# A three-stage attention and expert kernel: where the first pair's logits, the keys' low part, the rounding of x and one weight split stand in their engines' queues

### What does this kernel compute?

```python
# attention: 16 (batch, head) pairs of q, k, v, each 768 x 64; 16 cluster centroids per head
q_assign = argmax(q_n @ c_n.T);  k_assign = argmax(k_n @ c_n.T)      # normalised rows
scores = where(q_assign == k_assign, q @ k.T / 8, -1e9)
attn = exp(scores - max) / sum
x = attn @ v                                       # 1536 x 512 after joining heads
# rational MLP, 512 -> 2048 -> 512
h = x @ w_in;  g = (a0 + a1 h + a2 h^2 + a3 h^3) / (1 + |b0||h| + |b1| h^2)
x = g @ w_out
# 8 experts, 512 -> 1024 -> 512, with gates from 8 rounds of row and column scaling
out = sum_e P[:, e] * (relu(x @ w1[e]) @ w2[e])
```

### What does the change do?

Six edits, all in the attention stage.

- The key logits of pair 1 leave step 0 of pair 0 and stand ahead of it, behind the first two tiles' scores and a wait for `mask_rows`. In both logits of pair 1 a matmul of 384 columns is put ahead of each odd tile, three each, into bank 5 or 6, whose result nobody reads. `keep_clock(9)` becomes `keep_clock(11)`.
- `keys_lo` waits for the one-hot of its pair; the first `values` waits for pair 0's.
- `win_piece` of step 3 moves to step 6.
- `x_hi` and `x_lo` of pair m leave steps 10 and 11 of pair m+1 for step 1 of pair m+2; for pair 6 they stand at step 11 of pair 7, on ScalarE behind the probabilities' copy.
- On ScalarE and GpSimd pairs 0 and 1 are written out and the loop runs over pairs 2 to 6.

```diff
-                with eng.Fori(1, NP - 1) as it:
+                for pair in range(opening):
+                    for s in range(2 * QT):
+                        emit(pair, s, True, True)
+                with eng.Fori(opening, NP - 1) as it:
...
+            def keep_clock_on_scores(bank, n):
+                for _ in range(n):
+                    pe.matmul(ps[:, bank, 0:HS], Q1[:, 0, 0:P].bitcast(F32R), K1[:, 0, 0:HS].bitcast(F32R), start=True, stop=True)
...
+                    if isinstance(m, int) and m == 1 and t % 2:
+                        keep_clock_on_scores((5, 6)[which], 1)
...
-                if nxt and s in (0, 1):
+                if nxt and s in (0, 1) and not (isinstance(pair, int) and pair == 0 and s == 0):
                     logits(pair + 1, s)
...
-            keep_clock(9)
+            keep_clock(11)
...
             scores(0, 0, 1, 0)
+            pe.wait_ge(mask_rows, 2)
+            logits(1, 0)
             steps(emit, first_hidden)(pe)
...
-                if s == 10 and current and not (isinstance(pair, int) and pair == 0):
-                    x_hi(pair - 1)
+                if s == 1 and current and not (isinstance(pair, int) and pair < 2):
+                    x_hi(pair - 2)
...
+                if s == 11 and current and not nxt:
+                    x_hi(pair - 1)
...
-            steps(emit, first_reads)(act)
+            steps(emit, first_reads, opening=2)(act)
...
-                if s in (3, 8):
+                if s == 1 and not (isinstance(pair, int) and pair < 2):
+                    x_lo(pair - 2)
+                if s in (6, 8):
                     win_piece(pair * 2 + s // 8, s // 8, pair)
                 if nxt and s == 2:
                     rank(pair + 1)
                 if nxt and s == 4:
+                    pool.wait_ge(onehot_done, pair + 2)
+                    carry_wait()
                     keys_lo(pair + 1)
...
-                if s == 11 and started:
+                if s == 11 and not nxt:
                     x_lo(pair - 1)
...
+            pool.wait_ge(onehot_done, 1)
             values(0, 0, 0)
-            steps(emit)(pool)
+            steps(emit, opening=2)(pool)
```

More of the change, by code:

```diff
@@ L250, in build, with steps @@
         block = ctx.enter_context(nc.Block())
-        def steps(emit, tail=lambda t: None):
+        def steps(emit, tail=lambda t: None, opening=1):
             def run(eng):
-                for s in range(2 * QT):
-                    emit(0, s, True, True)
-                with eng.Fori(1, NP - 1) as it:
+                for pair in range(opening):
+                    for s in range(2 * QT):
+                        emit(pair, s, True, True)
+                with eng.Fori(opening, NP - 1) as it:
                     for s in range(2 * QT):
```

### What did one profiled run look like?

How to read it: one execution, slowest core, us unless ns; L and a number is a source line. 1 busy time by engine, 2 the same in 40 slices (tenths; PEclk the granted TensorE clock), 3 DMA queues, 4 the chain that set the end, 5 groups by cost and what they waited for, 6 DMA issues and landing times.

```text
span 1553.8 us, 25053 instructions
## 1 busy us (share of the span) xinstructions
PE 1530.8 (99%) x8297; PEld 1420.5 (91%) x8297; DVE 1050.2 (68%) x1828; ACT 582.2 (37%) x1219; POOL 558.4 (36%) x402
## 2 busy tenths in 40 slices
PE   8999999999999999999999999999999999999999
PEld 8989888999999998998989889989999999999997
DVE  6888887999888855456556555656565656565655
ACT  5888888878777520121111111111111111111111
POOL 3455653010000313984252342442433434425320
PEclk8999999999999999999999999999999999999999
DMA  4777674200000100110110110101101101011002
GB/s 113 174 187 173 158 184 124 92 1 1 1 1 14 55 15 14 42 41 28 41 55 14 42 41 28 41 14 41 41 27 41 41 27 42 13 41 55 13 14 81
DMA packets 74722, 84.28 MB, mean 54 GB/s; under 512 B 6768, under 2 KB 53008, under 8 KB 74640
## 3 DMA queue, kind: packets, MB, share of 16 engines
q1 hardware_dynamic: 74640, 83.33, 19.3%
HBM read 54.65 MB, written 3.19 MB: 37 GB/s over the span
## 4 chain that ended last, share of the span: by engine, by line
PE 86%; SPq 5%; DVE 2%; issue 2%; POOL 2%; DMA 1%; ACT 1%; POOLq 0%; ACTq 0%; DVEq 0%
PE ps L778 11%; PE ps L779 11%; PE ps L780 11%; PE ps L671 9%; PE ps L670 9%; PE ps L669 9%; PE ps L706 3%; PE ps L707 3%; PE ps L708 3%; PE ps L624 3%; PE ps L626 3%; PE ps L625 3%; SPq L379 3%; PE ps L597 2%; PE ps L581 2%
## 5 line engine op out<-in xcount | busy, mean ns | idle before, releaser
L1342 DVE SCALAR_TENSOR_TENSOR acc<-ps,gate,acc 128x512 f32<-128x512 f32 x372 | 278.9, 750 | 186.6 <-PE ps L780 186.6
L778 PE MATMUL ps<-w2h,hh 128*128 128x512 f32 x768 | 299.2, 390 | 1.5 <-DVE acc L1339 1.5
L780 PE MATMUL ps<-w2h,hl 128*128 128x512 f32 x768 | 299.2, 390 | 0.0
L779 PE MATMUL ps<-w2l,hh 128*128 128x512 f32 x768 | 299.2, 390 | 0.0
L997 ACT ACTIVATE hh<-ps 128x384 fp32r<-128x384 f32 x256 | 119.4, 490 | 371.4 <-PE ps L671 210.6
L1305 DVE SCALAR_TENSOR_TENSOR hl<-ps,hh 128x384 fp32r<-128x384 f32 x256 | 141.5, 553 | 96.4 <-ACT hh L997 90.3
L1035 ACT ACTIVATE p1s<-ps 128x384 f32<-128x384 f32 x56 | 27.5, 492 | 452.9 <-PE ps L671 452.9
L780 PEld LDWEIGHTS ps<-w2h,hl 128*128 128x128 f32 x768 | 144.2, 188 | 30.2
L778 PEld LDWEIGHTS ps<-w2h,hh 128*128 128x128 f32 x768 | 144.2, 188 | 29.8 <-DVE acc L1339 1.9
L779 PEld LDWEIGHTS ps<-w2l,hh 128*128 128x128 f32 x768 | 144.2, 188 | 28.0
L671 PE MATMUL ps<-XTh,w1l 128*128 128x384 f32 x448 | 150.8, 337 | 0.0
(11 more groups left out here) (171 smaller groups left out, 3416.6 us busy)
## 6 DMA issues: line engine op xcount, KB each, us to landing
raw<-in_w SPq DMA_DIRECT2D x64, 256.0 KB, 3.3
raw<-in_w SPq DMA_DIRECT2D x32, 512.0 KB, 3.6
K<-KH SPq DMA_DIRECT2D x30, 192.0 KB, 4.3
Q<-QH SPq DMA_DIRECT2D x30, 192.0 KB, 4.8
win_raw<-in_w_in SPq DMA_DIRECT2D x16, 256.0 KB, 3.8
Kraw<-in_kT SPq DMA_DIRECT2D x8, 384.0 KB, 3.1
Qraw<-in_qT SPq DMA_DIRECT2D x8, 384.0 KB, 4.1
vraw<-in_v SPq DMA_DIRECT2D x8, 384.0 KB, 3.2
```

What stands on the lines that cost most here:

```text
L778: pe.matmul(o, lh, w2h[b][:, fh, :], start=(fh == 0), stop=False)
L779: pe.matmul(o, lh, w2l[b][:, fh, :], start=False, stop=False)
L780: last = pe.matmul(o, ll, w2h[b][:, fh, :], start=False, stop=(fh == 1))
L1342: dve.scalar_tensor_tensor(out=acc[:, tt, :], in0=y, scalar=g, in1=acc[:, tt, :], op0=ALU.mult, op1=ALU.add).then_inc(y_added, 1)
```

### How fast was the old version?

| | us |
|---|---|
| median of three runs | 1554.94 (1552.2 to 1556.8) |
| profiled execution, device time | 1555.65 |
| its span in the trace | 1553.8 |
| TensorE busy in it | 1530.8 (99%) |
| VectorE, ScalarE, GpSimd busy | 1050.2, 582.2, 558.4 |
| 0 to 266 us: TensorE busy | 249.66 |
| 266 to 1554 us: TensorE busy | 1281.12 |

### Faster or slower?

Run time went down by 0.52%.

| kernel | median of its runs | runs | profiled execution, its span | ratio to before, 95% interval |
|---|---|---|---|---|
| before | 1555.55 us (1552.2 to 1556.8) | 6 | 1555.65, 1553.8 | |
| after | 1547.49 us (1544.72 to 1549.23) | 6 | 1548.05, 1546.1 | 0.9948 [0.9933, 0.9962] |

The changed kernel is 8.1 us faster. The forecast was 1553.2, no measurable change, with a range that ended at 1547.5. The time lies 0.01 us outside its low edge; what was off is the size of the gain, 8.1 us instead of 1.7.

What follows compares the result with a forecast made beforehand. TensorE was taken to bound the kernel, each attention pair set by the cycle through copied rows. Terms 3.5 - 1.1 - 2.0 + 0.6 + 0.7 = 1.7 us won gave 1553.95, less 0.7 for the profiled execution 1553.2; range 1547.5 to 1557.5.

Steps and rivals of the forecast that it cites:

- So each pair is a cycle: rows arrive, logits, one-hot, KL, values, SyncE, rows.: Attention loop over head pairs: this chain of waits was taken to set each pair's 31.29 us.
- A pair is then 31.7 us where it was 31.29: 0.4 lost in each of five pairs, 2.0: Attention loop: KL waiting for the one-hot was to lengthen the rows-to-rows cycle, losing 2.0 us in all.
- That doesn't make KL earlier, since KL now stands behind the one-hot: GpSimd in each pair: moving the weight split from ahead of KL was taken to bring KL no time.
- (c): Rival, attention loop: slower because the hand-over through the one-hot costs more; 0.5 us cancels the gain, 0.75 gives 1557; 13%.
- x, 0.6 + 0.7: Step 10, pair 6 and last pair: moving the rounding of x to step 1 wins back 0.6 and 0.7 us.
- Where TensorE waited for rows that was hidden: Step 10: the 0.83 us rounding of x was taken to show only twice, elsewhere covered by the wait for rows.
- The start, 3.5: Start of the attention stage: filled idle time and full clock from 21 to 31 us win 3.5 us, bounds -0.5 and 4.0.
- (a): Rival, step 10: rows stop being the bound as SyncE's run shortens; 1546 at best, 1549 for half; 20%.
- (b): Rival, start: the clock falls to half level anyway, the 3.5 us becomes 0, time 1556.8; 13%.
- (d): Rival, each pair: contention moves to VectorE's sums beside GpSimd's QL, 0 to 0.4 us in pairs now free, 1554; 4%.

Runs made afterwards that it cites:

- after_load_late: Changed kernel with each pair's second weight load issued behind the copies of the next pair's rows instead of ahead; 1545.66 us, ratio to before 0.9942.
- before_keys_wait: Kernel before with only the change's second part: KL waits for the one-hot and the weight split moves to step 6; 1551.75 us, ratio 0.9988.
- ql_behind_sums: Changed kernel with one wait more: GpSimd's QL starts only after VectorE's sums; 1548.87 us, ratio to before 0.9957.
- split_only: Kernel before with only the weight split moved from step 3 to step 6, no added wait for KL; 1551.36 us, ratio 0.9972.
- free_nostart: Changed kernel without the keys' wait for the one-hot and without TensorE's edits at the start; 1543.98 us, ratio to before 0.9929.
- no_start: Changed kernel with TensorE's start as it was before, ScalarE and GpSimd as changed; 1547.68 us, ratio to before 0.9951.
- x_only: Kernel before with only the rounding of x moved to step 1, its low part on GpSimd following; 1553.55 us, ratio 0.9992.

### Why was the prediction wrong?

**What bounds the kernel.** "So each pair is a cycle: rows arrive, logits, one-hot, KL, values, SyncE, rows." In the kernel before the one-hot is no link of it: KL started at 94.17, before the one-hot of 94.04 was done, and what it had waited for was the weight split, which had waited 0.42 us for its piece. That KL's start and the one-hot's undisturbed end both lie 15.2 us behind the rows (94.17 - 78.92 = 15.25 and the prediction's 15.22) is a coincidence that hid this. The cycle through the split is real but was one of three things within 0.8 us of one another. With the copies at 11.67 it closes in about 15.2 + 3.9 + 11.7 = 30.8 us (an estimate from these rows), and the kernel's second trace needs 31.56 without one wait for rows. The others are the one-hot held by KL, and the rounding of x. The prediction had rows for both (1.93 us at 62.52, and the earlier trace rows) and counted the stalled one-hot in pair 1 only. In the trace that it read, pair 6 has it too, 2.21 us at 218.71, and in the second trace all pairs from 1 to 6.

**The step that failed** is "A pair is then 31.7 us where it was 31.29: 0.4 lost in each of five pairs, 2.0". Its terms: from rows to KL 15.22 + 0.25 = 15.47 was right (15.41 at 75.17, and 0.19 us from one-hot to KL). From KL to SyncE 3.91 measured 3.59, because KL no longer runs beside the one-hot; the prediction kept the duration of the contended KL although what stretches it was taken away. The copies at 12.3, the middle of two pairs that waited for them, measured 11.33 and 11.61 in the two traces of the changed kernel, and 11.5 to 11.8 in all the others but the first and after_load_late, of either order of work. The first trace, with its mean of 12.07, is the slowest of the sixteen, and the prediction took it for the kernel's own. The cycle is 15.4 + 3.6 + 11.5 = 30.5 us, and the pair took 30.7. before_keys_wait tests these terms without the other parts: 31.27 us a pair, and 1.9 us won where 3.1 were to be lost.

**"That doesn't make KL earlier, since KL now stands behind the one-hot"** is true of the changed kernel and hid the strongest single edit. On the kernel before, the split stood in KL's chain: SyncE's queue, the piece's landing (0.24 to 0.97 us of waiting in five pairs), two instructions, KL. Taking it out wins 4.4 us. The row was there, KL at 94.17 straight behind its predecessor; the prediction used it only as a reason against rival (c).

**x, 0.6 + 0.7.** The mechanism was right and the size depended on the rows: 1.2 us on the kernel before (interval -0.8 to 3.1, 1.3 forecast), 2.8 in the changed one. "Where TensorE waited for rows that was hidden" holds pair by pair; once half the pairs don't wait, the rounding is in the open there. The terms had been priced one at a time against the old waits.

**The start, 3.5.** Between the first traces of the two kernels it is 3.6, with the clock at 1.00 as forecast, though two of its terms were off: the two added clock-keeping matmuls were taken at 0.35 us each, but eleven took 3.50 us where nine had taken 3.12, and TensorE didn't wait for rows at 44.20 at all. In the times it is 2.8, 2.2 and 0.5 by the ratios, some 2. That fits the traces, in which three of seven executions of the old start lack the slow stretch; that it is the whole reason isn't shown.

**The rivals.** What came is nearest to (a), rows stop being the bound, which stood at 1546 to 1549 with 20%, though three of the six pairs still waited for rows. (b), the half level from 21 to 31 us, did not occur in any trace with the edits. (c) hung on a hand-over above 0.5 us; it was 0.19. (d)'s stall occurred exactly, the sums held until QL's end (95.37 + 1.43 = 96.80 against 94.94 + 1.84 = 96.78), and ql_behind_sums shows its price inside the changed kernel to be nothing that can be measured, as the lower bound of 0 had it. By the rule of the Trainium skill (SBUF — State Buffer, "Who interferes with whom") the first to start holds the ports for its whole instruction; the two traces of the kernel before agree, 0.58 us for the one-hot that came first and 2.02 for the one that came second.

**The sum.** Of 8.1 us, the parts alone on the kernel before give 2.8 + 1.9 + 1.2 = 5.9. The other 2.2 may be what x gains when the rows stop hiding it (2.8 - 1.2 = 1.6); with intervals of about 2 us on each part it isn't shown to be more than noise. The forecast also took 0.7 us off because the profiled execution lay so far above the median of three runs; with six runs it lies 0.1 above, so the same sum would stand at 1553.9.

The keys' wait costs the change 5.1 us. Without it the same kernel stands at 1542.6, and with QL behind the sums at 1541.5, both faster than either kernel of the comparison.

### What carries over to other kernels?

When several chains meet in a loop within a microsecond, one trace shows one of its rhythms: ask whether a stalled instruction of one pair could be the rule in another execution, and price each edit against both. A wait of about 2 us may cost more than its length: here the half-level clock followed all three of them. An edit that only moves work off a shared in-order queue may matter through what that work waits for, here a weight piece behind other copies, not through its own two instructions. And before two engines are kept apart by a wait, move the work that makes them collide: here the order that came by itself was 5 us better than the one that was enforced.

### What did the runs show of the hardware?

**The half-level clock comes at different places.** The sixteen traces are of two kinds. In seven the first one-hot stands at 13.83 to 13.91 us and the DMA share from 10 to 15 us is 0.46 to 0.50; in these the clock is 1.00 from 5 to 20 us. In nine it stands at 11.37 to 12.25, with a share of 0.83 to 1.00, and the clock is below 1.00 from 5 to 10 and from 10 to 15 us. With the old start the three traces of the first kind (both of the kernel before, and split_only) then have 0.50 to 0.52 from 20.9 to 31.2 us; of the four of the second kind free_nostart has 0.62 there, and no_start, x_only and before_keys_wait have 1.00. The rows of split_only, then of after_load_late, which has the new start: 10 to 15 us and 20.9 to 31.2 each.

```profile
10.00:15.00 5.00, 4.71 (x21) 4.40 (x21) 2.79 (x5) 0.60 (x1) 1.61 (x3) 1.00 0.46 152
20.90:31.20 10.30, 10.30 (x48) 10.20 (x48) 5.74 (x9) 4.49 (x10) 1.02 (x1) 0.52 0.09 26
```

```profile
10.00:15.00 5.00, 5.00 (x21) 4.89 (x19) 3.36 (x7) 1.45 (x3) 1.51 (x2) 0.54 0.86 254
20.90:31.20 10.30, 9.12 (x64) 8.01 (x63) 9.43 (x17) 8.62 (x19) 3.79 (x4) 1.00 0.00 1
```

All nine traces with the new start have 1.00 in the second stretch. The early low stretch comes with the old start and with the new one, with TensorE busy for all 5.00 us of it in after_load_late. What decides between the kinds was not found; their first loads arrive at different times, so the zero of their time axes may not be the same event. A low stretch also comes far behind the edits: after has 0.50 from 553.5 to 556.5 us with TensorE busy throughout, and eight of the sixteen traces, of either order of work, have such a one between 546 and 567 us. The first trace of the kernel before has none. It doesn't show in the sum: the changed kernel leads by 7.5 us at the end of the attention stage and by 7.7 at the end of the program, since in the kernel before TensorE waits 1.5 us for VectorE's acc (L1339) behind that place, and 0.7 in the changed one.

**A queue of copies varies more than expected.** K<-MR, 48 KB, landed between 2.7 and 4.5 us after its issue within the pairs of the two traces of the changed kernel, and in 5.0 once in before_keys_wait; the whole run from vraw took 10.8 to 12.7 us with the same copies, in all pairs but the first, in fifteen traces. With one 256 KB load less ahead of it (after_load_late), it took 10.0 to 10.6.
